# Adding the squares of a and b by a transfer on GpSimd's queue instead of on VectorE

**Profiler page.** How to read it: one execution, slowest core, us unless ns; L and a number is a source line. 1 busy time by engine, 2 the same in 40 slices (tenths; PEclk the granted TensorE clock), 3 DMA queues, 4 the chain that set the end, 5 groups by cost and what they waited for, 6 DMA issues and landing times.

```text
span 1125.1 us, 14940 instructions
## 1 busy us (share of the span) xinstructions
PE 1004.7 (89%) x5832; PEld 903.6 (80%) x5832; DVE 685.7 (61%) x1208; ACT 512.7 (46%) x815; POOL 34.9 (3%) x34
## 2 busy tenths in 40 slices
PE   0025599999999999999999989999999999999997
PEld 0024598999999999999999988888888888888886
DVE  4998989989898998998533653422324224223221
ACT  5424466575765766655545752323233223232211
POOL 0000000000000000000000006000000000000000
PEclk9999899999999999999999999999999999999999
DMA  5356451725527255361712522010010100000000
GB/s 182 82 156 211 121 182 45 248 67 141 176 71 232 57 156 161 95 194 36 210 51 59 173 71 91 1 57 1 1 56 0 35 21 0 29 1 0 29 1 31
DMA packets 76759, 99.23 MB, mean 88 GB/s; under 512 B 4754, under 2 KB 60050, under 8 KB 75666
## 3 DMA queue, kind: packets, MB, share of 16 engines
q1 hardware_dynamic: 69554, 81.81, 24.4%
q10 hardware_dynamic: 7136, 16.52, 4.3%
HBM read 65.28 MB, written 33.03 MB: 87 GB/s over the span
## 4 chain that ended last, share of the span: by engine, by line
PE 63%; DVE 16%; DMA 8%; ACT 7%; issue 4%; ACTq 1%; SPq 0%; POOL 0%; DVEq 0%
PE s_val L1316 13%; PE s_gate L1316 13%; PE s_acc L1297 13%; PE f_acc L308 9%; PE f_up L299 8%; DMA f_big<-aP 4%; PE f_turn L804 2%; DMA kd<-f_kpk 2%; DVE f_ramp L722 1%; DVE f_prd L563 1%; DVE f_prd L620 1%; DVE f_g_lo L727 1%; DMA f_qT<-qd 1%; PE f_turn L835 1%; DVE f_at L698 1%
## 5 line engine op out<-in xcount | busy, mean ns | idle before, releaser
L1268 DVE TENSOR_TENSOR s_silu<-s_silu,s_val 128x512 f32<-128x512 f32 x72 | 49.5, 687 | 234.2 <-PE s_val L1316 234.2
L299 PE MATMUL f_up<-f_x_hi,f_wi_hi 128*128 128x384 f32 x384 | 132.0, 344 | 8.3 <-DVE f_x_lo L717 8.3
L308 PE MATMUL f_acc<-f_g_hi,f_wo_hi 128*128 128x384 f32 x384 | 134.1, 349 | 5.2 <-DVE f_g_lo L727 5.2
L299 PE MATMUL f_up<-f_x_hi,f_wi_lo 128*128 128x384 f32 x384 | 129.7, 338 | 0.0
L299 PE MATMUL f_up<-f_x_lo,f_wi_hi 128*128 128x384 f32 x384 | 129.5, 337 | 0.0
L308 PE MATMUL f_acc<-f_g_hi,f_wo_lo 128*128 128x384 f32 x384 | 129.0, 336 | 0.0
L308 PE MATMUL f_acc<-f_g_lo,f_wo_hi 128*128 128x384 f32 x384 | 128.9, 336 | 0.0
L1246 ACT ACTIVATE s_g_hi<-s_silu 128x512 fp32r<-128x512 f32 x72 | 45.5, 632 | 158.9 <-DVE s_silu L1268 158.9
L511 ACT ACTIVATE f_g_hi<-f_ramp 128x384 fp32r<-128x384 f32 x128 | 66.9, 522 | 88.6 <-DVE f_ramp L722 83.6
L1244 ACT ACTIVATE s_silu<-s_gate 128x512 f32<-128x512 f32 x72 | 43.0, 597 | 131.4 <-PE s_gate L1316 131.4
L504 ACT ACTIVATE f_ramp<-f_up,f_consts 128x384 f32<-128x384 f32 x128 | 73.3, 573 | 48.0 <-PE f_up L299 43.7
(11 more groups left out here) (123 smaller groups left out, 2079.6 us busy)
## 6 DMA issues: line engine op xcount, KB each, us to landing
qd<-f_qpk SPq DMA_DIRECT2D x24, 384.0 KB, 3.3
kd<-f_kpk SPq DMA_DIRECT2D x24, 384.0 KB, 3.9
f_kT<-kd SPq DMA_DIRECT2D x24, 384.0 KB, 3.6
f_qT<-qd SPq DMA_DIRECT2D x24, 384.0 KB, 4.5
f_big<-aP ACTq DMA_DIRECT2D x6, 1152.0 KB, 8.7
f_kk<-kP SPq DMA_DIRECT2D x8, 576.0 KB, 5.7
f_qraw<-qP SPq DMA_DIRECT2D x24, 192.0 KB, 3.8
f_v<-vP SPq DMA_DIRECT2D x24, 192.0 KB, 4.2
```

The costliest lines, as they stand in the source:

```text
L299: last = nc.tensor.matmul(dst, w[:, i, k, :], xs[:, k, :], start=(k == 0 and w is wi[0] and xs is x[0]), stop=(k == KT - 1 and w is wi[1]))
L308: last = nc.tensor.matmul(acc[k][:, :], w[:, i, k * P:(k + 1) * P], g[:, t % LAG, :], start=(i == 0 and w is wo[0] and g is g_hi), stop=(i ...
L1268: nc.vector.tensor_tensor(silu[:, i % LAG, :], silu[:, i % LAG, :], ps_val[i % 2][:, :], ALU.mult)\
```

**Starting point.**

- median of 3 runs: 1126.47 us (1126.26 to 1126.75)
- the profiled execution: 1126.83 us, span 1125.1 us
- TensorE busy: 1004.7 us (89%)
- VectorE busy: 685.7 us (61%)
- ScalarE busy: 512.7 us (46%)
- GpSimd busy: 34.9 us (3%)
- start of the first up-matmul of step 0, by the chain: 138.02 us

**Reference program.**

```python
def _attn_ref(q, k, v, a_re, a_im):            # B, H, S, D = 4, 8, 768, 48
    mag = np.sqrt(a_re * a_re + a_im * a_im)
    scale = np.minimum(mag, 0.999) / (mag + 1e-06)
    a_re_n, a_im_n = (a_re * scale, a_im * scale)
    for t in range(S):                         # a complex state per head, S_re and S_im [D, D]
        new_re = ar * S_re - ai * S_im         # ar, ai: row t of a_re_n, a_im_n
        new_im = ar * S_im + ai * S_re
        S_re, S_im = (new_re + kv, new_im)     # kv: outer product of k[t] and v[t]
        y[:, :, t] = einsum('bhd,bhde->bhe', q[:, :, t], S_re)

# then, on the 3072 tokens of 384 values
h = x @ w_in                                   # 384 x 2048
g = where(h >= 1, h, where(h <= -1, 0, (h + 1) ** 2 / 4))
x = g @ w_out
xn = x / sqrt(mean(x * x) + 1e-6) * rms_g
out = (silu(xn @ w_gate) * (xn @ w_val)) @ w_out2   # hidden width 1536
```

**Change tried.** For every half but the first, the add of the two squares leaves VectorE. GpSimd's queue issues a transfer from one row of `wrk` to the other, in SBUF, that adds what it brings to what is there. ScalarE's root waits for this transfer and stands in slot 8 instead of slot 6; logarithm and exponential move from slot 7 to slot 8, after the root and the copy of the high part. VectorE's own count `norm_dve` then takes four per half, not five.

```diff
@@ -256,9 +256,9 @@
     [("y", 0, 1), "hi", ("a_load", 3), "up", ("kt", 1, 1)],
     ["hi", "up"],
     [("squares", 3), "hi", "up"],
-    [("root", 3), "hi", "up"],
-    [("y", 1, 1), ("xhi", 0, 1), "hi", ("inverse", 3), "up"],
     ["hi", "up"],
+    [("y", 1, 1), ("xhi", 0, 1), "hi", "up"],
+    [("root", 3), "hi", ("inverse", 3), "up"],
     ["hi", ("kt", 2, 1), "up"],
     ["hi", ("xhi", 1, 1), "up", ("pow", 0, 2, 2)],
     [("pow", 2, 3, 2), "hi", ("pow_inverse", 2), "up"],
@@ -341,6 +341,7 @@
         q_stored, k_stored, qT_loaded, kT_loaded = sem("q_stored"), sem("k_stored"), sem("qT_loaded"), sem("kT_loaded")
         y_stored, xf_loaded = sem("y_stored"), sem("xf_loaded")
         norm_act, norm_dve = sem("norm_act"), sem("norm_dve")
+        first_summed, summed = sem("first_summed"), sem("summed")
         scan_link = sem("scan_link")
         pow_act, pow_dve = sem("pow_act"), sem("pow_dve")
         qk_done = sem("qk_done")
@@ -438,11 +439,14 @@
 
         def act_squares(act, h):
             act.wait_ge(a_loaded[h % 2], 16 * (h // 2 + 1))
-            wait(act, norm_dve, 5 * h)
+            wait(act, norm_dve, 4 * h)
             nc.scalar.activation(wrk[:, :, :], big[:, rows_of(h % 2), :], ACT.Square).then_inc(norm_act, 1)
 
         def act_root(act, h):
-            act.wait_ge(norm_dve, 5 * h + 1)
+            if h == 0:
+                act.wait_ge(first_summed, 1)
+            else:
+                act.wait_ge(summed, 16 * h)
             nc.scalar.activation(wrk[:, 0, :], wrk[:, 0, :], ACT.Sqrt).then_inc(norm_act, 1)
 
         def act_inverse(act, h):
@@ -452,7 +456,7 @@
             nc.scalar.activation(wrk[:, 1, :], wrk[:, 1, :], ACT.Exp, scale=-1.0).then_inc(norm_act, 1)
 
         def act_nim(act, h):
-            act.wait_ge(norm_dve, 5 * h + 5)
+            act.wait_ge(norm_dve, 4 * h + 4)
             wait(act, pow_dve, pow_count(h))
             nc.scalar.activation(big[:, NIM, :], big[:, IM[h % 2], :], ACT.Copy, scale=-1.0)\
               .then_inc(norm_act, 1)
@@ -556,6 +560,12 @@
 
 
 
+        def pool_sum_squares(pool, h):
+            pool.wait_ge(norm_act, 5 * h + 1)
+            pool.dma_start(wrk[:, 0, :], wrk[:, 1, :], accum_op=ALU.add).then_inc(summed, 16)
+
+
+
         def dve_mul_add(dve, at, m, factor, three, out):
 
             view = prd[:, 0:4 * m].rearrange("p (f c a) -> p f c a", f=2, c=2)
@@ -624,8 +634,11 @@
               .then_inc(scan_link, 1)
 
         def dve_power_in(dve, h):
+
+            if h > 0:
+                return
             dve.wait_ge(norm_act, 5 * h + 1)
-            nc.vector.tensor_tensor(wrk[:, 0, :], wrk[:, 0, :], wrk[:, 1, :], ALU.add).then_inc(norm_dve, 1)
+            nc.vector.tensor_tensor(wrk[:, 0, :], wrk[:, 0, :], wrk[:, 1, :], ALU.add).then_inc(first_summed, 1)
 
         def dve_scale(dve, h, m):
             prod = prd[:, 0:SLOT]
@@ -635,16 +648,16 @@
                 nc.vector.scalar_tensor_tensor(out=prod, in0=wrk[:, 0, :], scalar=NORM_EPS, in1=wrk[:, 1, :],
                                                op0=ALU.add, op1=ALU.mult).then_inc(norm_dve, 1)
             elif m == 1:
-                dve.wait_ge(norm_dve, 5 * h + 2)
+                dve.wait_ge(norm_dve, 4 * h + 1)
                 nc.vector.scalar_tensor_tensor(out=wrk[:, 1, :], in0=prod, scalar=2.0, in1=wrk[:, 1, :],
                                                op0=ALU.subtract, op1=ALU.mult, reverse0=True).then_inc(norm_dve, 1)
             else:
-                dve.wait_ge(norm_dve, 5 * h + 3)
+                dve.wait_ge(norm_dve, 4 * h + 2)
                 nc.vector.scalar_tensor_tensor(out=wrk[:, 0, :], in0=wrk[:, 0, :], scalar=NORM_MAX,
                                                in1=wrk[:, 1, :], op0=ALU.min, op1=ALU.mult).then_inc(norm_dve, 1)
 
         def dve_normalise(dve, h):
-            dve.wait_ge(norm_dve, 5 * h + 4)
+            dve.wait_ge(norm_dve, 4 * h + 3)
             rows = big[:, rows_of(h % 2), :]
             nc.vector.tensor_tensor(rows, rows, wide(wrk[:, 0, :], 1, 2), ALU.mult)\
               .then_inc(norm_dve, 1)
@@ -919,6 +932,8 @@
                                     pattern=[[-1, BLK], [-BLK, CB]], channel_multiplier=1).then_inc(masks_done, 1)
             nc.gpsimd.affine_select(out=order, in_=order, compare_op=ALU.is_ge, fill=0.0, base=0,
                                     pattern=[[1, BLK], [BLK, CB]], channel_multiplier=-1).then_inc(masks_done, 1)
+            for h in range(1, STEPS):
+                pool_sum_squares(pool, h)
             second["gpsimd"](pool)
 
         @block.scalar
```

**Forecast.** TensorE was taken to bound the steps, and a chain through VectorE, ScalarE and transfers the start before 137 us. Gains of 1.36 + 0.4 + 0.5 = 2.3 us took 1126.5 to 1124.2 us, range 1119 to 1132.

**After the run.** New time over old: 1.012, so slower.

The changed kernel takes 1141.61 us (median of 4 runs, 1140.41 to 1143.86), beside 1126.61 us for the kernel before on the same chip: ratio 1.012, 95% interval 1.0101 to 1.0138. It is 15 us slower. The prediction was 1124.2 us, and the measured time lies above its range of 1119 to 1132 us.

A forecast was written before the change was run, and what follows sets the result against it.

The forecast's parts named there:

- VectorE's 1.36 us per half is worth little, 0.5 us in all: Steps: VectorE's 1.36 us saved in each of seven halves is mostly off the path; 0.5 us counted, idle for squares included.
- the 65 us taken for a step: Steps from 140 us: in a 65 us step TensorE is busy 63.02 us and VectorE 58.94, so TensorE sets the pace.
- the stretch in which TensorE was said to wait only 1.5 us for low parts: Between 130 and 660 us: TensorE waits only 1.5 us for VectorE's low parts.
- TensorE lags three slots, about 12 us, so this should be absorbed: Steps: ScalarE's root, loads, copy, logarithm and exponential, about 7.9 us ahead of a slot's ramp, leave little loss.
- The start was to come 1.8 us earlier (1.36 and 0.4): Before 137 us: 1.36 us saved at the second half's add, 0.4 us net at the third half.
- the 1.36 us saved at the second half: Before the steps: the second half's add lies on the chain where VectorE works without a gap; 1.36 us saved.
- up to 3.7 us said: Third half's add, before the steps: masks, second chunk's output and the load queue come up to 3.7 us earlier.
- its 3.7 us in full, as the sum had it: Before the steps: root with two table loads moves behind ScalarE's input copy, ahead of the keys' copy; loss 3.7 us, partly hidden.
- The transfer would land in 7 to 9 us: Third half, before the steps: adding transfer estimated at 7 to 9 us, landing about 104, near when ScalarE is free.
- The strongest way to slower, 1144 us: Transfer takes 15 us or more, ScalarE stands 3 us in each of five steps, start slips 3 us; slower overall 0.23.

**Why the prediction was wrong.**

The forecast was a small gain, to 1124.2 us, and the kernel became 15.0 us slower (1126.61 to 1141.61 us). **The main cause is the row of work that the new places put on ScalarE ahead of slot 8's ramp (the first part of the activation): two table loads, root, a copy, logarithm and exponential.** With only logarithm and exponential moved behind that ramp (the swap, below), and everything else of the change kept, the kernel took 1130.55 us: 11.1 us came back. With the add of the squares on VectorE again and only the places kept, it took 1150.06 us, so the adding transfer is not the cause; it took back 8.5 us of the loss.

- **TensorE sets the pace in the steps, so VectorE's 1.36 us per half is worth little, 0.5 us in all: this held against the kernel before, but not at the new places.** VectorE's busy time fell by 8.5 us in all. With the start as before, five transfers, and the row broken up, the kernel took 1128.71 us, ratio 1.0011 (0.9997 to 1.0025): no gain. With root, logarithm and exponential at the new places, though, VectorE's add costs 8.5 us against the transfer. Two readings were loose and changed nothing: the 65 us taken for a step are the length of a window, a step took 68.7 us; and in the stretch in which TensorE was said to wait only 1.5 us for low parts, it also waits 8.3 us for the low part of an input, until 132.3 us, before the steps are full.
- **"TensorE lags three slots, about 12 us, so this should be absorbed": this step failed, and the steps lost 13.0 us.** It set the length of the row on ScalarE (7.9 us by the prediction, measured 6.6) against the lag of three slots between a slot's up-matmuls and its down-matmuls, and left out what else stands in those slots on the way to TensorE. In the kernel before, the ramp of slot 8 in step 2 started at 311.39 us, only 6.2 us ahead of its down-matmuls at 317.62. Of these, 5.2 us are taken by the ramp, the scan work and the low part (the remainder that VectorE forms for the down-matmuls), so the slack was 1.0 us, not 12; in steps 0 and 1 it was 1.2 and 1.7 us. In step 2 of the changed kernel the ramp of slot 8 started at 322.45 us, 5.3 us after the root; VectorE, stopped 2.35 us for it, then had three scan operations of its own list, 3 us, ahead of the low part at 327.10 us. The down-matmuls of slot 11 had stood 1.2 us by then. Over steps 0 to 4 this wait grew from 1.5 to 7.2 us. The step treated lag as slack that was all free.
- **The price of a stall was not only the stall.** Three times, in steps 0 to 2, TensorE's granted clock fell to 0.50 for 3.4 us at such waits, and down-matmuls took 522 ns instead of 334. At half speed for 3.4 us, TensorE gets through 1.7 us less work, 5.1 us for the three. Waits for the low part (5.7 us more), queries (1.9 more) and state (1.1 more), less the 2.8 us of waits for masked products that went away, and the clock's 5.1 come to 11.0 of the 13.0 us that steps 0 to 5 lost; 2 us are not assigned; some 0.5 us of them are idle time and 1.5 us slower work, as TensorE was idle 6.4 us more and busy 6.6 us more in all. Steps 3 and 4 lost 2.0 and 3.0 us at full clock, so the clock adds to the loss and does not make it.
- **The start was to come 1.8 us earlier (1.36 and 0.4) and came 3.2 us later** (first up-matmul at 141.21 instead of 138.02 us). Three things made the difference:
  - The first half's root now stands behind two weight copies, 1.56 us, that follow slot 7. Root starts at 12.22 instead of 11.01 us, and the chain is 1.2 us late at 24.69 us. This uses up the 1.36 us saved at the second half: at the store of the keys the chain stands at 67.98 us, before at 67.94.
  - VectorE's masked products of the second chunk did come 3.3 us earlier (94.59 instead of 97.87 us), of up to 3.7 us said. But the gain ended at SyncE's queue. The four issues ahead of the load of the attention output took it 4.9 us instead of 2.7 us (one of them 2.64 instead of 1.26 us), so that load was issued at 101.80 instead of 102.86 us. It then took 6.61 instead of 5.83 us, and ScalarE's input copy came at 108.44 instead of 108.72 us. Of 3.7 us counted as gain, 0.3 us arrived. In the three profiles with an adding transfer issued just ahead, the issues took 4.6 to 4.9 us, and in the five without one 2.6 to 3.0 us; the issues also fall 3 us or more earlier there, and the two were not separated. The load itself took 6.3 to 6.6 us with it and 5.0 to 6.4 us without, which shows no clear effect.
  - The root with its loads behind that copy cost its 3.7 us in full, as the sum had it: the product of queries and keys started 3.6 us late. With the copy of the keys put ahead of root, logarithm and exponential, the swap in slot 8 and all seven transfers kept, the first up-matmul started at 139.27 us and the kernel took 1128.69 us, beside 1130.55 us without that edit. Putting halves 1 and 2 back as before, on top of the swap, gave 137.63 us and 1128.71 us; on top of the unswapped order it gave 138.48 us, but 1141.58 us, no gain by the median. The 2 us that the start is worth are no larger than the spread between runs: the start shows in the profiles, and in the times it isn't shown.
- **The transfer would land in 7 to 9 us, beside the ScalarE work: right where it was estimated, before step 0.** There it took 8.1 us; over all seven it took 6.1 to 8.1 us, median 6.9. In step 2 it landed at 311.20 us, and root, which needs it, started at 317.19 us. The Trainium skill, "DMA: Bandwidth & Descriptors", section "Anatomy of one DMA — SWDGE (gpsimd) path", has a fit of 2.0 us plus the bytes at 436 GB/s; for these 589,824 bytes that is an estimate of 3.4 us. The trace does not agree for this adding transfer, with 6.9 us, and the measurement decides.
- **The strongest way to slower, 1144 us, had nearly the right size for the wrong reason.** It had ScalarE standing at the root for a transfer of 15 us. ScalarE never stood; it worked, and the ramp behind it was late for that reason.

What the transfer is worth depends on where the root stands. With the root in slot 8 it saves 8.5 us (1150.06 against 1141.61), and 9.1 us with the swap (1139.64 against 1130.55). Where those come from is seen in part: in the profiles of the second pair the start is 1.7 us apart (143.01 and 141.36) and the steps 3.2 us (420.3 and 417.1). These two profiled executions are themselves only 4.1 us apart (1135.88 and 1131.82), so the rest isn't explained by them. Against the kernel before, whose root stands in slot 6, five transfers with the root in slot 8 saved nothing.

**What to carry to other kernels.**

An engine's lag to its consumer is slack only after everything that stands in the same in-order lists on the way is taken off. Follow the one late result through each engine's list, here ramp, scan work, low part, down-matmul, and read from the trace how early it arrives (here 1.0 to 1.7 us), before calling a burst absorbed. When a piece of work has no urgent reader (logarithm and exponential were read two slots later), put it behind the piece that has one: that alone was worth 11 us here. And when work moves in a schedule that also serves the start, check the order there as well, where fixed pieces such as weight copies stand between the slots.

**What the runs showed of the hardware.**

- In steps 0 to 2 of the changed kernel TensorE stood 1.1 to 1.4 us for the queries and within 3 us again 0.7 to 1.2 us for the low part, in an otherwise full stretch, and 3.4 us at a granted clock of 0.50 went with each pair. In step 4 a pair of 1.4 and 0.9 us left the clock at 1.00. A single wait of 1.7 us left it at 1.00 in the kernel before (until 368.83 us), while one of 1.8 us with the add on VectorE and only the places kept (until 384.18 us) was followed by 3.4 us at 0.50. So the length of the waits alone does not tell here. With the swap, which took the waits for the low part from 7.2 to 1.9 us, the clock was 1.00 from 146 us to the end of step 5.
- An adding transfer within SBUF of 576 KB took 6.1 to 8.1 us to its landing and 0.86 us of GpSimd's time to issue; a plain load of the same size took 5.6 us in the same kernel.
- A table load on ScalarE took 1.28 us, and the next operation started within 0.02 us of its end (315.89 and 317.19 us in the changed kernel).
- Before step 0, where TensorE is mostly idle, the clock differs between profiled executions: in the window from 130 to 140 us it was 0.70 in the kernel before, 0.53 in the changed kernel and 0.50 with the swap in slot 8. Further ahead the view of the clock can't be relied on: with the add on VectorE and the swap it has 1.00 from 120 to 146 us, while the matmuls from 143.19 us took 0.52 us each, as they do at 0.50 elsewhere. In the changed kernel the 16 matmuls of the product took 3.77 us at 117.91 us and 1.79 us at 142.83 us, both shown at 1.00.
